# Routing counts with 128-column weights and flags spread over 128 rows

### What is the reference?

```python
logits = x @ w_gate                      # 3072 x 8
order = np.argsort(-logits.flatten())
for idx in order:
    tok, e = idx // E, idx % E
    if assigned[tok] >= 0 or counts[e] >= cap: continue
    assigned[tok] = e; counts[e] += 1
for e in range(E):
    mask = assigned == e
    out[mask] = np.maximum(x[mask] @ w1[e], 0.0) @ w2[e]
```

### What does the change do?

The weights of each counting product become a 128-column window of a longer tile (`best_wide`): columns 0 to 7 are those of before, the other 120 belong to the next token groups or are zero, and their results are not read. The spread of the flags reads all 128 rows of `flag` (rows 8 to 127 are zero) and of `ones_b` and not 8. The sums are padded to 128 columns in the same way. GpSimd clears the three tiles at the start of the kernel.

```diff
--- before.py
+++ after.py
@@ -280,7 +280,10 @@
         big_all = sb("big_all", [P, 4])
         t3 = sb("t3", [P, NC, E])
         t3b = sb("t3b", [P, NC, E])
-        best = sb("best", [P, NC, E], BF16)
+
+
+        best_wide = sb("best_wide", [P, (NC - 1) * E + P], BF16)
+        best = best_wide[:, 0:NC * E].rearrange("p (c e) -> p c e", e=E)
         asg = sb("asg", [P, NC])
         pen = sb("pen", [P, E])
         nrem = sb("nrem", [P, E])
@@ -294,7 +297,7 @@
         flag = sb("flag", [P, TMAX], BF16)
         gt = sb("gt", [P, NC])
         eqt = sb("eqt", [P, NC])
-        sums = sb("sums", [P, 2 * E], BF16)
+        sums = sb("sums", [P, P], BF16)
         d8 = sb("d8", [P, E])
         u8 = sb("u8", [P, E])
         es = sb("es", [P, E])
@@ -712,6 +715,9 @@
             nc.gpsimd.memset(asg[:, :], 0.0).then_inc(s_set, 1)
             nc.gpsimd.memset(nrem[:, :], -float(CAP)).then_inc(s_set, 1)
             nc.gpsimd.memset(run[:, :], 0.0).then_inc(s_set, 1)
+            nc.gpsimd.memset(best_wide[:, NC * E:], 0.0).then_inc(s_set, 1)
+            nc.gpsimd.memset(flag[:, :], 0.0).then_inc(s_set, 1)
+            nc.gpsimd.memset(sums[:, :], 0.0).then_inc(s_set, 1)
             pool.sem_inc(s_stored, 1)
 
             for u in range(PAIRS, UNITS):
@@ -996,7 +1002,7 @@
 
             dve.wait_ge(s_x2ev, 2 * B - 1)
             dve.wait_ge(s_last, 2)
-            dve.wait_ge(s_set, 5)
+            dve.wait_ge(s_set, 8)
             steps_done = [0, 0]
 
             def note(ins):
@@ -1415,13 +1421,13 @@
 
                         pe.sem_inc(s_mark, 1)
                         for c in range(NC):
-                            last = nc.tensor.matmul(ring[0:E, 0, 0:TMAX], best[:, c, :], above[:, c, 0:TMAX],
+                            last = nc.tensor.matmul(ring[:, 0, 0:TMAX], best_wide[:, c * E:c * E + P], above[:, c, 0:TMAX],
                                                     start=(c == 0), stop=(c == NC - 1))
                     else:
-                        last = nc.tensor.matmul(ring[:, 1, 0:TMAX], ones_b[0:E, :], flag[0:E, 0:TMAX], start=True, stop=True)
+                        last = nc.tensor.matmul(ring[:, 1, 0:TMAX], ones_b[:, :], flag[:, 0:TMAX], start=True, stop=True)
                 elif j == 2 * ROUNDS:
-                    nc.tensor.matmul(ring[0:E, 2, 2 * E:2 * E + 1], sums[:, 0:E], ones_b[:, 0:1], start=True, stop=True)
-                    last = nc.tensor.matmul(ring[:, 2, 0:2 * E], ones_b[:, :], sums[:, :], start=True, stop=True)
+                    nc.tensor.matmul(ring[:, 2, 2 * E:2 * E + 1], sums[:, :], ones_b[:, 0:1], start=True, stop=True)
+                    last = nc.tensor.matmul(ring[:, 2, 0:2 * E], ones_b[:, :], sums[:, 0:2 * E], start=True, stop=True)
                 elif j < LIST:
                     at = 32 if j == TIES else 160
                     nc.tensor.matmul(ring[:, 2, at:at + NC], upto_b[:, :], tie[:, :], start=True, stop=False)
```

### What does the profiler show before the change?

How to read it: one execution, slowest core, us unless ns; L and a number is a source line. 1 busy time by engine, 2 the same in 40 slices (tenths; PEclk the granted TensorE clock), 3 DMA queues, 4 the chain that set the end, 5 groups by cost and what they waited for, 6 DMA issues and landing times.

```text
span 1071.6 us, 23067 instructions
## 1 busy us (share of the span) xinstructions
PE 1001.7 (93%) x9390; PEld 601.7 (56%) x9390; DVE 538.8 (50%) x1283; ACT 457.5 (43%) x1074; POOL 288.3 (27%) x279
## 2 busy tenths in 40 slices
PE   4659999999999999999999999896999999999996
PEld 4635656556556556566565554454555555555553
DVE  3665445445445455455455322474665756756600
ACT  3446466666666666566566536201011111111120
POOL 1053233343343344343243200002113113022121
PEclk8669999999999999999999999996999999999998
DMA  6740121211211211211210100012304314214120
GB/s 202 238 128 23 42 57 30 64 44 29 65 43 30 65 43 29 67 41 29 69 39 13 34 7 23 8 71 85 140 24 162 125 38 162 105 59 147 67 110 22
DMA packets 51304, 74.44 MB, mean 69 GB/s; under 512 B 27008, under 2 KB 45568, under 8 KB 48768
## 3 DMA queue, kind: packets, MB, share of 16 engines
q1 hardware_dynamic: 45824, 38.37, 12.1%
q0 software_dynamic: 5376, 34.61, 8.8%
HBM read 58.80 MB, written 9.44 MB: 64 GB/s over the span
## 4 chain that ended last, share of the span: by engine, by line
PE 90%; ACT 4%; DVE 2%; issue 1%; DMA 1%; POOL 1%; SPq 0%; DVEq 0%; POOLq 0%; ACTq 0%
PE banks L1329 24%; PE banks L1344 22%; PE banks L1455 13%; PE banks L1464 10%; PE banks L1376 3%; PE banks L1256 3%; PE banks L1418 3%; PE banks L1276 2%; PE banks L1251 2%; PE banks L1476 1%; PE banks L1293 1%; PE banks L1234 1%; PE banks L1210 1%; ACT work L856 1%; PE banks L1221 1%
## 5 line engine op out<-in xcount | busy, mean ns | idle before, releaser
L1329 PE MATMUL banks<-xT,wi 128*128 128x384 f32 x768 | 275.6, 497 | 7.2 <-DMA xT<-work 6.1
L1344 PE MATMUL banks<-wo,g 128*128 128x392 f32 x672 | 245.4, 501 | 0.0
L670 POOL TENSOR_TENSOR work<-work 128x384 f32<-128x384 f32 x112 | 130.0, 1180 | 266.7 <-ACT work L595 251.3
L1329 PEld LDWEIGHTS banks<-xT,wi 128*128 128x128 f32 x768 | 141.2, 191 | 101.4 <-issue 7.8
L1344 PEld LDWEIGHTS banks<-wo,g 128*128 128x128 f32 x672 | 121.2, 190 | 74.0
L1455 PE MATMUL banks<-work 128*128 128x384 f32 x384 | 147.4, 510 | 5.4 <-ACT work L856 5.4
L779 ACT ACTIVATE sp<-banks 128x384 f32<-128x384 f32 x128 | 62.9, 491 | 209.2 <-PE banks L1329 209.2
L954 DVE SCALAR_TENSOR_TENSOR g<-banks,sp 128x384 f32<-128x384 f32 x112 | 62.1, 555 | 153.2 <-ACT sp L783 153.2
L1464 PE MATMUL banks<-work 128*128 128x384 f32 x336 | 119.8, 492 | 0.0
L676 POOL TENSOR_TENSOR work<-work 128x384 f32<-128x384 f32 x84 | 84.9, 1026 | 123.7 <-ACT work L602 123.7
L861 ACT ACTIVATE work<-banks 128x384 f32<-128x384 f32 x64 | 31.4, 491 | 201.0 <-PE banks L1455 201.0
(11 more groups left out here) (166 smaller groups left out, 1072.3 us busy)
## 6 DMA issues: line engine op xcount, KB each, us to landing
work<-in_f SPq DMA_DIRECT2D x64, 72.0 KB, 2.1
work<-in_k SPq DMA_DIRECT2D x64, 72.0 KB, 2.1
work<-in_q SPq DMA_DIRECT2D x64, 72.0 KB, 2.0
work<-in_v SPq DMA_DIRECT2D x32, 144.0 KB, 2.2
x_rows<-x2s SPq DMA_DIRECT2D x7, 576.0 KB, 3.4
xT<-work SPq DMA_DIRECT2D x96, 36.0 KB, 1.9
wi<-in_w_in SPq DMA_DIRECT2D x2, 1536.0 KB, 7.1
work<-in_w_outT SPq DMA_DIRECT2D x1, 3072.0 KB, 15.2
```

Of the source, the lines that this page charges most:

```text
L670: ops.tensor_tensor(dst[rows, z, :], src[rows, s, :], expo[rows, (7 * u + e) % EXPO, :], ALU.mult).then_inc(done, 1)
L1329: last = nc.tensor.matmul(h_ps[:, n % 2, 0:TOK], wi[:, kk, ft * P:(ft + 1) * P], xT[:, t % 2, kk, :], start=(kk == 0), stop=(kk == KT - 1))
L1344: last = nc.tensor.matmul(x2_ps[:, m, 0:OW], g[:, n % 4, m * P:(m + 1) * P], wo[:, ft, :], start=(ft == 0), stop=(ft == FT - 1))
```

### How long did it take before?

| what | value |
|---|---|
| time, median of 3 runs (lowest to highest) | 1075.21 us (1073.79 to 1075.77) |
| the profiled execution, its own time | 1073.82 us |
| its span in the profile | 1071.6 us |
| TensorE busy, whole span | 1001.7 us (93%) |
| mean granted TensorE clock | 0.966 |
| granted clock, 732 to 775 us / 775 to 1030 us | 0.89 / 1.00 |
| from one expert's long row of down products to the next one's (812.87 to 854.67 us) | 41.80 us |
| starts of the five counts of one routing | 776.80, 781.60, 786.36, 791.11, 795.87 us |
| VectorE waiting for the counts, all 40 rounds | 82.4 us |
| VectorE waiting for the spread flags, all 40 rounds | 25.9 us |
| TensorE waiting for VectorE at the counts | 3.4 us, once |

### Faster or slower?

The edit saved 0.81% of the run time.

The kernel after took 1064.88 us (median of 5 runs, 1063.70 to 1069.13) against 1074.44 us before (median of 5, 1072.62 to 1075.77). The ratio of the two is 0.9919, with a 95% interval of 0.9895 to 0.9942: about 9 us faster, and 9.56 us by the medians. The profiled execution took 1063.70 us, its span 1061.5 us against 1071.6 us; the mean granted clock is 0.967 against 0.966.

A forecast was written before the change was run, and what follows sets the result against it. TensorE, running its queue in order, was taken to bind, with VectorE also binding only in the flag loop. Seven experts at 1.9 us (13 us) plus 1.5 us for the first routing gave 14.5 us: 1060.7 us, range 1055.5 to 1067.

The forecast's parts named there:

- Counts to spread: From the counting matmuls to the spread of the flags: about 0.35 us saved, four times per expert (rounds 1 to 4).
- The drain before the spread: Between the float32 product's second pass and the flag spread: about 0.19 us of the late start is a drain.
- The way out of the counts: After the 24 counting matmuls of 63 columns: the next product starts 0.10 us late.
- The full width: In the counting matmuls: using the full array width saves 2 to 3 ns a matmul.
- Rounds 0 and 1: First two search rounds, where TensorE binds: drains cost about 0.1 us each, 0.4 us per expert besides counts to spread.
- Hidden losses: Drains leaving the spread and entering the next counts: hidden, as VectorE ends the comparison 2.9 us after the spread.
- The sum: Whole kernel: 1.9 us per expert, 13 us for seven experts, 1.5 us for the first routing, 14.5 us together.
- at the sums: At the product of the sums, once per expert: 0.07 us saved.
- the first routing: The first routing, beside the last rows: 1.5 us saved.
- The strongest way to be slower: Wide load unhidden, adding 25 ns less 5 to 960 matmuls: 19 us against 14.5 won, about 1080 us; slower 0.04.

### Why was the prediction right, and where its sizes were off?

The forecast was 1060.7 us, a gain of 14.5 us, with a range of 1055.5 to 1067; the kernel took 1064.88 us, a gain of 9.6 us. The direction and the mechanism were right, the size by half too large. Two terms of the sum were over-sized: above all the time from the counts to the spread, and what rounds 0 and 1 win beside it.

**The main cause.** One search round has, on TensorE, 24 counting matmuls (before: 8 columns of weights), a float32 product of two passes that fills the array, the spread of the flags (before: 8 rows), and more full products. TensorE loses about 0.1 us each time it goes from a product that fills the array to one of 8 columns or 8 rows, and again on the way back (the prediction calls each such loss a drain); the change makes all of them full, and the losses go. With only the counts at 128 columns the step from counts to spread fell from 1.69 to 1.58 us and the kernel to 0.9946 of its time; with only the spread on 128 rows to 1.59 us and 0.9969; with both to 1.48 us and 0.9919. With 64 columns and rows the losses are all back (1.70 us, ratio 1.0003). With 96 they are gone (spread 0.73 us after the product, before 0.85). The Trainium skill, page "TensorEngine Tiling (Array Packing)", section "Key Properties", says that changing the tiling mode drains TensorE. These runs agree, with 0.10 us for the way into the spread and 0.11 us for the way out of the counts, in a kernel that never asked for tiling but only used few columns or rows.

What TensorE does in that 0.1 us is not shown outright. Another account would be that the weight load of a switched product is no longer taken ahead: the spread's load starts 0.20 us ahead of its matmul in the kernel after, and together with it before. Against a bare load time speaks that the loss is 0.09 to 0.10 us both ahead of the counts, whose loads of 8 columns take 88 ns, and ahead of a full float32 pass, whose load takes 190 ns, and that the spread's load itself starts late, 0.41 us behind the start of the pass before it, where the next pass of a long row starts 0.32 us behind. So it looks like a wait that comes ahead of the load. No run separates the two further.

**Counts to spread, 0.35 us forecast, 0.21 us measured.** This is the step that failed most, by its size; it enters four times per expert, so 0.56 of the 0.8 us per expert that did not come. It had three parts, and the misses of the first and the third (0.09 and some 0.06 us) make up the difference:
- The drain before the spread was read as 0.19 us, on the supposition that the two passes of the product before it start 0.32 us apart. They do so in a long row. But the first float32 pass after a short bf16 group takes 0.40 us even where nothing drains: the pair lasts 0.89 us in the kernel after and one pass alone 0.486 us, so the second starts 0.40 us after the first. Before, the pair lasted 0.91 us, so the second started 0.42 us behind, and the row that the prediction read already had that 0.91. Of the 0.19 us, 0.08 stayed in the kernel after; with the spread alone widened 0.10 us were won.
- The way out of the counts was read as 0.10 us. That was right: with the counts alone widened 0.11 us were won, 0.08 us ahead of the next product and 0.02 to 0.03 us in its first pass.
- The full width was to save 2 to 3 ns a matmul, a term for which no row of the trace before gave a reason. It saved nothing: 24 counts took 0.91 to 0.92 us before and 0.92 after.

**Rounds 0 and 1, 0.4 us forecast beside that, 0.16 us measured.** The way into the counts was won in both (0.09 us each). The rest was not there: the counts of round 0 still end in the same wait for VectorE (1.29 us to the spread in both kernels), and behind that spread the first transpose now starts 0.19 us later where it was 0.13; why is open.

**Hidden losses: right.** Forecast was that what TensorE loses behind the spread and before the next counts lies under VectorE's 2.9 us in the later rounds. From spread to next counts it is 3.07 us before and 3.06 after. With one product more behind the spread, so that TensorE binds, the change saves 0.22 us there too (3.55 to 3.33 us). Whoever had counted these too would have forecast some 0.7 us more per expert (three rounds of 0.22).

**The sum.** 1.08 us per expert came instead of 1.9: four times 0.21, the 0.16 of rounds 0 and 1, 0.06 at the sums (0.07 forecast) and 0.01 elsewhere. That is 7.65 us instead of 13 for the seven (1.15 + 6.50); the first routing gave 1.16 us instead of 1.5. Together 8.8 us. In the two profiled executions another 1.57 us lie in the first store and gather of rows, which the forecast did not have; so far as the measured gain of 9.6 us owes something to it, it lies nearer to the forecast by luck.

The largest part of the 1.57 us is the first gather instruction on GpSimd, 2.32 us before and 0.95 after. What sets it is where it falls beside VectorE's comparison of 1.7 us. Of the 192 gathers of rows in the eight traces, the 56 that started while a comparison ran all ended 0.82 or 0.83 us after its end, and took 1.34 to 2.47 us; the other 136 took 0.94 to 0.98 us. The first gather started 0.09 to 0.24 us behind the comparison's start in the four traces whose counts have 8 or 64 columns, and 0.04 to 0.20 us ahead of it in the four with 96 or 128. It waits for the store of the rows, which landed sooner in those four (the gather began 3.45 to 3.61 us after the store's issue, against 3.75 to 3.90 us). Why the store lands sooner there, and so whether this part belongs to the change, stays open; there is one trace of each kernel.

**The strongest way to be slower: not at 128 columns, but at 96.** The fear was that the wide load would not be hidden and add some 20 ns to each counting matmul. At 128 columns it is hidden: the load takes 100 ns on average, but the pace stays. With 96 columns the matmuls started 45 ns apart instead of 32 and the kernel became slower than before (1.0029). The prediction had argued from another product of the kernel, float16 weights of 128x128 with 3 columns, whose matmuls start 25 ns apart. That was sound because the width is the same; for 96 columns it would have misled. The Trainium skill, page "TensorE: Matmul & The Clock Gate", section "Weight-path perf modes — Fast Weight Load (FWL) and DoubleRow", says that the fast load is on when the weights are 128 and the type is not FP32; the load times agree with it (88 ns at 8 columns, 113 at 64, 128 at 96, but 100 at 128).

### What carries over to other kernels?

When small products stand between full ones on TensorE, look at the start distances around them: if the next start comes about 0.1 us late on the way in and on the way out, padding the small product with unread columns or zero rows to all 128 removes it, and 128 is better than 96, whose load is slower. Count only the losses in stretches where TensorE ends last; in three of the five rounds here those behind the spread and before the counts lay under VectorE's chain. And take the undisturbed distance for such an estimate from a place with the same neighbours, since a pass behind a short product is not spaced like one in a long row.

### What did the runs show of the hardware?

- The switch depends on width in steps: 8 and 64 columns or rows cost the 0.1 us (0.85 us from product to spread), 96 and 128 do not (0.73 and 0.72 us). Widths between 64 and 96, and below 64 other than 8, were not run.
- A bf16 weight load of 96 columns takes longer (128 ns) than one of 128 (100 ns), and 24 accumulated matmuls of 63 columns then start 45 ns apart instead of 32. With 64 columns of weights the load takes 113 ns and the pace is 32 ns as well.
- In the kernel before, the weight load of the first count in rounds 0 and 1 and that of the spread start only with their matmul; in the kernel after, the first load of the counts in rounds 0 and 1 starts about 0.32 us ahead of it, during the last pass of the product before (772.79 to 773.11 us and 777.52 to 777.84 us).
- The first float32 pass behind a short bf16 product takes 0.40 us instead of 0.32 us with no switch at all. Its load starts 0.03 us ahead of it (783.13 and 783.16 us), where inside a row of full products each load starts with the pass before, 0.32 us ahead; that the load is then not hidden is likely, but was not tried.
- A gather instruction on GpSimd that starts while VectorE's 1.7 us comparison runs ends 0.82 or 0.83 us after the comparison (56 of 56, up to 2.47 us long); all others took 0.94 to 0.98 us (136).
